# Layer norm tiles 4 to 7 turned by way of DRAM and VectorE instead of by TensorE

**Profiler page.** One profiled execution on the slowest core, in us unless ns is written; L12 is line 12 of the kernel. 1 busy time (PEld: TensorE's weight loads), 2 busy tenths in 40 slices (PEclk: granted clock), 3 DMA queues, 4 the chain that ended last, 5 costly groups with the idle time before them and its releaser, 6 DMA issues.

```text
span 519.7 us, 9072 instructions
## 1 busy us (share of the span) xinstructions
PE 506.5 (97%) x3428; PEld 412.3 (79%) x3428; DVE 254.8 (49%) x611; ACT 202.6 (39%) x394; POOL 221.2 (43%) x186
## 2 busy tenths in 40 slices
PE   7998999999999999999999999999999999999997
PEld 6777877777778788878777888788888888788886
DVE  3788734436352444545456666573436541832223
ACT  1778554455445235352535455453322120500000
POOL 3115552832345748584848587664504111000000
PEclk9899999999999999999999999999999999999999
DMA  9977979442223454353456999997647755776661
GB/s 175 180 170 157 214 141 232 77 130 82 80 84 128 130 148 140 104 141 102 141 135 144 284 277 297 250 295 272 256 106 227 195 173 158 226 251 202 191 209 45
DMA packets 189059, 90.30 MB, mean 174 GB/s; under 512 B 148120, under 2 KB 172952, under 8 KB 187288
## 3 DMA queue, kind: packets, MB, share of 16 engines
q1 hardware_dynamic: 174754, 75.28, 56.9%
q10 hardware_dynamic: 13462, 11.82, 7.4%
q0 software_dynamic: 800, 2.62, 1.3%
HBM read 70.12 MB, written 19.14 MB: 172 GB/s over the span
## 4 chain that ended last, share of the span: by engine, by line
PE 80%; DVE 7%; DMA 6%; issue 2%; SPq 2%; ACTq 1%; ACT 1%; POOL 1%; POOLq 0%; DVEq 0%
PE bank L915 69%; PE bank L989 3%; PE bank L1025 3%; DMA ln_sq<-ln_split 2%; PE bank L1004 2%; DMA tokT<-tok_split 1%; DMA qk_nat<-in_q 1%; ACTq L852 1%; DVE x L1481 1%; PE bank L952 1%; DVE turn_r L1436 1%; PE bank L921 1%; SPq L381 1%; DVE hs L1501 1%; DMA w_raw<-in_moe_w_ch 1%
## 5 line engine op out<-in xcount | busy, mean ns | idle before, releaser
L915 PE MATMUL bank<-w2s,hs 128*128 128x512 f32 x576 | 144.2, 396 | 1.7 <-DVE hs L1501 1.7
L915 PE MATMUL bank<-xT,w1s 128*128 128x512 f32 (+1 forms) x588 | 139.4, 383 | 0.0
L915 PEld LDWEIGHTS bank<-w2s,hs 128*128 128x128 f32 x576 | 105.8, 188 | 25.6 <-DVE hs L1501 3.6
L915 PEld LDWEIGHTS bank<-xT,w1s 128*128 128x128 f32 x588 | 106.6, 188 | 20.9 <-DVE xT L1415 0.2
L613 POOL TENSOR_TENSOR w1s<-w_raw,w1s 128x512 fp32r<-128x512 f32 x47 | 62.7, 1334 | 113.2 <-ACT w2s L745 113.1
L915 PE MATMUL bank<-zs,tokT 128*128 128x512 f32 x432 | 100.7, 390 | 0.2 <-DMA tokT<-tok_split 0.2
L915 PEld LDWEIGHTS bank<-zs,tokT 128*128 128x128 f32 x432 | 80.8, 188 | 18.1 <-DMA tokT<-tok_split 1.0
L615 POOL TENSOR_TENSOR w2s<-w_raw,w2s 128x512 fp32r<-128x512 f32 x48 | 68.9, 1436 | 0.0
L1501 DVE SCALAR_TENSOR_TENSOR hs<-bank,hs 128x512 fp32r<-128x512 f32 x48 | 33.0, 688 | 72.2 <-ACT hs L798 72.2
L798 ACT ACTIVATE hs<-bank 128x512 fp32r<-128x512 f32 x48 | 28.6, 595 | 60.0 <-PE bank L915 60.0
L669 POOL DMA_DIRECT2D out<-y_out x10 | 5.8, 578 | 96.8 <-DVE y_out L1552 96.8
(11 more groups left out here) (118 smaller groups left out, 538.1 us busy)
## 6 DMA issues: line engine op xcount, KB each, us to landing
w_raw<-in_moe_w_ch SPq DMA_DIRECT2D x96, 256.0 KB, 3.3
tokT<-tok_split SPq DMA_DIRECT2D x12, 1536.0 KB, 7.2
tok_split<-tokT ACTq DMA_DIRECT2D x12, 768.0 KB, 5.1
u_split<-u SPq DMA_DIRECT2D x11, 256.0 KB, 2.2
u_sq<-u_split SPq DMA_DIRECT2D x44, 64.0 KB, 2.4
vwin<-in_v SPq DMA_DIRECT2D x15, 176.0 KB
x_split<-x SPq DMA_DIRECT2D x10, 256.0 KB, 3.4
x_sq<-x_split SPq DMA_DIRECT2D x40, 64.0 KB, 3.8
```

The source lines that it names most:

```text
L915: mm = pe.matmul(dst, lhs(a), rhs(b), start=first and i == 0, stop=last and i == 2)
```

**Starting point.**

| what | value |
|---|---|
| time, median of 3 runs | 516.98 us (516.65 to 517.51) |
| profiled execution, its own time | 521.49 us |
| profiled execution, span | 519.7 us |
| PE busy | 506.5 us, 97% of the span |
| DVE, ACT, POOL busy | 254.8, 202.6, 221.2 us |
| granted PE clock | 0.997 |
| chain that ended last | PE 80%, DVE 7%, DMA 6% |
| DVE: `hs` low part, one (L1501) | 0.69 us |
| DVE: one tile transposed within squares (L1392) | 0.73 us |
| DVE: `xT` low part, one (L1415) | 0.68 us |
| DVE: `lowest_of`, eight instructions in a row | 0.9 us |
| ACT: `hs` high part, one (L798) | 0.60 us |
| ACT: `xT` high part, one (L756) | 0.59 us |
| ACT: `exponent`, four instructions (L709) | 1.25 us |
| ACT: both weight high parts of a step (L742, L745) | 1.2 us |
| POOL: both weight low parts of a step (L613, L615) | 2.6 us |

**Computes.**

```python
xn = (x - mu) / np.sqrt(var + 1e-06) * g_ln
ch = np.maximum(xn @ w_ch1, 0.0) @ w_ch2
x = x + ch
```

```python
theta = x @ w_theta
zr, zi = x * np.cos(theta), x * np.sin(theta)
y = einsum('ts,bsd->btd', w_tok_r, zr) + einsum('ts,bsd->btd', w_tok_i, zi)
u = x + y
out = u + np.maximum(u @ w_ch, 0.0)
```

**Patch.** Tiles 4 to 7 no longer go through PE. DVE centres them in steps 7, 8, 11 and 12, ACT stores each to DRAM at the end of that step and issues the four reads of its squares in the next one, and DVE transposes the squares into a buffer in SBUF in steps 9, 10, 13 and 14, where ACT and DVE then make the parts of `xT`. A read waits until the tile before it has been transposed, since both use one square buffer. The trips of the `x2` tiles are issued at other steps, and tile 0 of `x2` is now transposed by PE in step 17. Two waits of PE on `xT` go, and two waits are added for memory that is used again.

```diff
@@ -65,7 +65,7 @@
 
     tok_split = nc.dram_tensor("tok_split", [ST, P, 2 * 2 * ST * P], F32, kind="Internal").ap()
 
-    ln_split = nc.dram_tensor("ln_split", [CT, P, D], F32, kind="Internal").ap()
+    ln_split = nc.dram_tensor("ln_split", [2 * CT, P, D], F32, kind="Internal").ap()
     x2_split = nc.dram_tensor("x2_split", [TT, P, D], F32, kind="Internal").ap()
     u_split = nc.dram_tensor("u_split", [TT - 1, P, D], F32, kind="Internal").ap()
 
@@ -128,7 +128,8 @@
     prob = at("prob", [P, 2, GROUP, SCOLS], F32, XT + 79872)
 
 
-    ln_sq = at("ln_sq", [P, D], F32, LOW + 5 * 2048)
+    ln_sq = [at("ln_sq0", [P, D], F32, 26112 + 6144), at("ln_sq1", [P, D], F32, LOW + 5 * 2048)]
+    ln_flat = [at(f"ln_flat{i}", [P, D], F32, 26112 + 8192 + 2048 * i) for i in range(2)]
     x2_sq = [at("x2_sq0", [P, D], F32, LOW + 4 * 2048), at("x2_sq1", [P, D], F32, XT + 73728)]
     x2_sq += [at(f"x2_sq{i}", [P, D], F32, XT + 16384 + 2048 * (i - 1)) for i in range(2, 5)]
     u_sq = at("u_sq", [P, D], F32, XT + 16384)
@@ -219,7 +220,8 @@
 
     LEAD = N_GROUPS // B
     TURNED = LEAD + GROUPS
-    LN_STEPS = {9: CT, 10: CT + 1, 12: CT + 2, 13: CT + 3}
+    LN_CENTRES = {7: CT, 8: CT + 1, 11: CT + 2, 12: CT + 3}
+    LN_STEPS = {9: CT, 10: CT + 1, 13: CT + 2, 14: CT + 3}
 
     def beside(s):
 
@@ -275,7 +277,7 @@
 
     def by_trip(t):
 
-        return t < TT and t not in (CT, 2 * CT)
+        return t < TT and t % CT != 0
 
     def trips_before(t):
 
@@ -288,6 +290,10 @@
     def square(tile, sj):
 
         return tile[SQUARE * sj:SQUARE * (sj + 1), :].rearrange("p (k ti c) -> p k ti c", k=KD, c=SQUARE)
+
+    def ln_turned_to(n):
+
+        return ln_flat[n % 2] if CT <= n < 2 * CT else ln_bank(n)
 
     def ln_buf(n):
 
@@ -452,13 +458,11 @@
             def trip_x2(s):
 
                 c, q = s // FT, s % FT // BODY
-                if c == 1 and s % BODY == 1:
-                    store_x2(q)
-                    reload_x2(q)
-                if c == 2 and s % BODY == 3 and q < CT - 1:
-                    store_x2(CT + q + 1)
-                if c == 2 and s % BODY == 0 and q >= 1:
-                    reload_x2(CT + q)
+                t = CT * (c - 1) + q + 1
+                if c >= 1 and q < CT - 1 and s % BODY == 2:
+                    store_x2(t)
+                if c >= 1 and q < CT - 1 and s % BODY == 3:
+                    reload_x2(t)
 
             for s in range(5, 2 * FT):
                 load_w(s + 2, s % 2)
@@ -659,6 +663,7 @@
                 if s == FT - 1:
 
                     pool.wait_ge(th_hi, 1)
+                    pool.wait_ge(xT_lo, 2 * CT)
                     pool.tensor_tensor(th[:, 1], th_raw[:, :, :], th[:, 0].bitcast(F32), ALU.subtract).then_inc(th_lo, 1)
                 if r == 3 and c >= 1:
                     rotate(i - CT)
@@ -754,7 +759,7 @@
                 if c >= 2:
                     act.wait_ge(mm1_done, FT * (c - 1))
                 act.activation(xT[:, c % 2, 0, :, bass.ds(q * P, P)],
-                               ln_bank(n)[:, :].rearrange("p (k n) -> p k n", k=KD), ACT.Copy).then_inc(xT_hi, 1)
+                               ln_turned_to(n)[:, :].rearrange("p (k n) -> p k n", k=KD), ACT.Copy).then_inc(xT_hi, 1)
 
             def x2T_high(t):
                 act.wait_ge(x2_turned, t + 1)
@@ -796,6 +801,22 @@
                 if s >= 2:
                     act.wait_ge(mm2_done, s - 1)
                 act.activation(hs[:, s % 2, 0], h_bank(s)[:, :], ACT.Relu).then_inc(h_hi, 1)
+
+            def store_ln(n):
+
+                act.wait_ge(ln_centred, n + 1)
+                act.dma_start(ln_split[n - CT], ln_buf(n)).then_inc(ln_out, 16)
+
+            def reload_ln(n):
+
+                if n == CT:
+                    act.wait_ge(q_swapped, N_GROUPS - TURNED)
+                elif n == 2 * CT:
+                    act.wait_ge(x2_done, 1)
+                act.wait_ge(ln_turned, n)
+                act.wait_ge(ln_out, 16 * (n - CT + 1))
+                for sj in range(P // SQUARE):
+                    act.dma_start(square(ln_sq[n // CT - 1], sj), squares(ln_split[n - CT])[sj]).then_inc(ln_back, 16)
 
             xT_high(2, 2, 0)
             xT_high(3, 3, 0)
@@ -813,14 +834,19 @@
                     relu_high(s)
                 if s in SCALED_AT:
                     scale_q(SCALED_AT[s])
+                if s - 1 in LN_CENTRES:
+                    reload_ln(LN_CENTRES[s - 1])
                 if s in LN_STEPS:
                     xT_high(LN_STEPS[s], LN_STEPS[s] - CT, 1)
                 if beside(s) is not None:
                     exponent(beside(s))
                 if s >= 2:
                     w_high(s + 2, (s + 2) % 4)
+                if s in LN_CENTRES:
+                    store_ln(LN_CENTRES[s])
                 if s == FT - 2:
                     act.wait_ge(theta_in, 16)
+                    act.wait_ge(ln_turned, 2 * CT)
                     act.activation(th[:, 0], th_raw[:, :, :], ACT.Copy).then_inc(th_hi, 1)
 
             def tok_high(m, ri):
@@ -837,19 +863,6 @@
                 act.wait_ge(tok_lo, 2 * m + ri + 1)
                 act.dma_start(tok_split[m].rearrange("p (a c n) -> p a c n", a=2, c=2 * ST)[:, :, ST * ri:ST * (ri + 1)],
                               tokT[0][:, :, ST * ri:ST * (ri + 1)].bitcast(F32)).then_inc(tok_saved[ri], 16)
-
-            def store_ln(n):
-
-                act.wait_ge(ln_centred, n + 1)
-                act.dma_start(ln_split[n - 2 * CT], ln_buf(n)).then_inc(ln_out, 16)
-
-            def reload_ln(n):
-
-                act.wait_ge(x2_done, 1)
-                act.wait_ge(ln_turned, n)
-                act.wait_ge(ln_out, 16 * (n - 2 * CT + 1))
-                for sj in range(P // SQUARE):
-                    act.dma_start(square(ln_sq, sj), squares(ln_split[n - 2 * CT])[sj]).then_inc(ln_back, 16)
 
             for s in range(FT, STEPS):
                 c, i, r = s // FT, s // BODY, s % BODY
@@ -1010,8 +1023,6 @@
                 pe.wait_ge(p_kept, n + 1)
                 if 1 <= n < LEAD:
                     pe.wait_ge(attn_out, n)
-                if n >= LEAD and n - LEAD + 1 in LN_STEPS:
-                    pe.wait_ge(xT_lo, LN_STEPS[n - LEAD + 1] + 1)
                 if g == 0:
                     pe.wait_ge(v_in[i % 4], 128 * (i // 4 + 1))
                     if i < 5:
@@ -1058,16 +1069,9 @@
             def ln_turn(n):
 
                 pe.wait_ge(ln_centred, n + 1)
-                if n < CT:
-                    pe.wait_ge(lowest, GROUP * LEAD)
-                    if n == CT - 1:
-                        pe.wait_ge(xT_lo, 1)
-                else:
-
-                    pe.wait_ge(p_kept, N_GROUPS if n >= CT + 2 else LEAD + 9 + n - CT)
-                    if n == CT + 3:
-                        pe.wait_ge(attn_out, N_GROUPS)
-                    pe.wait_ge(xT_lo, n)
+                pe.wait_ge(lowest, GROUP * LEAD)
+                if n == CT - 1:
+                    pe.wait_ge(xT_lo, 1)
                 turn(ln_bank(n), lambda k: ln_buf(n)[:, k * P:(k + 1) * P]).then_inc(ln_turned, 1)
 
             def x2_turn(t):
@@ -1162,8 +1166,6 @@
                 if valued_at(s) is not None:
                     turn_p(valued_at(s))
                 hidden(s, 1)
-                if s in LN_STEPS:
-                    ln_turn(LN_STEPS[s])
                 if beside(s) is not None:
                     scores(beside(s))
                 project(s - 1, 0)
@@ -1175,8 +1177,8 @@
                 c, i, r = s // FT, s // BODY, s % BODY
                 hidden(s, 0)
                 hidden(s, 1)
-                if s == 2 * FT + 1:
-                    x2_turn(CT)
+                if r == 1 and not by_trip(i - CT):
+                    x2_turn(i - CT)
                 project(s - 1, 0)
                 project(s - 1, 1)
                 if r == 2:
@@ -1387,9 +1389,12 @@
 
             def ln_swap(n):
 
-                dve.wait_ge(ln_back, 64 * (n - 2 * CT + 1))
-                dve.wait_ge(x2T_lo, n - 2 * CT + 1)
-                dve.transpose(ln_bank(n)[:, :], ln_sq[:, :]).then_inc(ln_turned, 1)
+                dve.wait_ge(ln_back, 64 * (n - CT + 1))
+                if n >= 2 * CT:
+                    dve.wait_ge(x2T_lo, n - 2 * CT + 1)
+                elif n >= CT + 2:
+                    dve.wait_ge(xT_lo, n - 1)
+                dve.transpose(ln_turned_to(n)[:, :], ln_sq[n // CT - 1][:, :]).then_inc(ln_turned, 1)
 
             def x2_swap(t):
 
@@ -1412,7 +1417,7 @@
             def xT_low(n, q, c):
                 dve.wait_ge(xT_hi, n + 1)
                 at_q = bass.ds(q * P, P)
-                dve.tensor_tensor(xT[:, c % 2, 1, :, at_q], ln_bank(n)[:, :].rearrange("p (k n) -> p k n", k=KD),
+                dve.tensor_tensor(xT[:, c % 2, 1, :, at_q], ln_turned_to(n)[:, :].rearrange("p (k n) -> p k n", k=KD),
                                   xT[:, c % 2, 0, :, at_q].bitcast(F32), ALU.subtract).then_inc(xT_lo, 1)
 
             def x2T_low(t):
@@ -1506,17 +1511,18 @@
```

(9 more changed lines are left out.)

**Forecast.** PE, busy for 97% of the span, was taken to bound the kernel. From 516.98 us, less 2.0 saved, plus waits of 2.4 (step 9), 1.1 (step 13) and 0.1 (step 8), came 518.6 us, range 516.3 to 520.4.

**After the run.** Change in run time: +2.2%.

The changed kernel took 529.75 us (median of 4 runs, 524.37 to 530.45), the kernel before 517.22 us (516.65 to 517.51). The ratio is 1.0221, with a 95% interval from 1.0153 to 1.0289: slower, by 12.5 us between the medians and 11.4 us by the ratio, which is formed from means. The runs of the changed kernel lie 6 us apart. The three of about 530 us had a mean granted PE clock of 0.990 to 0.997, the one of 524.37 us had 1.0.

What follows compares the result with a forecast made beforehand.

Steps and rivals of the forecast that it cites:

- the main mechanism: On ACT: issuing the four reads of a tile holds it for 2.65 us, ahead of work that PE waits for.
- The gain of about 2.0 us: On PE: four turns of 0.44 us go, 1.76 us, and the 0.27 us wait for `xT` in step 12.
- The exponents of step 9: ACT's chain in step 9 ends at 132.4 us; PE wants the probabilities at 130.1 us and waits about 2.4 us.
- The reads of step 8: Step 8 was called near its limit and put at 0.1 us.
- The new turn of x2 tile 0: On PE in step 17, just ahead of a product that waited 0.70 us for `hs`: should cost about nothing.
- the wait ahead of step 15: In step 13 reads delay the weight copies; POOL ends 1.2 us later, PE comes 0.44 us sooner: 1.1 us more waiting.
- the x2 trips: The earlier trips of the `x2` tiles were called off the path, with no term in the sum.

**Why the prediction was wrong.**

The kernel was forecast to become 1.6 us slower, at 518.6 us with a range to 520.4. It took 529.75 us, 2.2% more than before. The direction and the main mechanism were right, the size was not.

**The main cause.** ACT issues the four DRAM reads of each of tiles 4 to 7 in its own list, 2.63 us a tile, in front of the exponents and the weight copies that PE wants next, and with them stand the waits that the reads need. PE then waits 0.33 us in step 9, 2.33 us in step 10 and 3.28 us ahead of step 15. With the layer norm part of the change alone the kernel is 1.5% slower than before (ratio 1.0149, 1.0078 to 1.0219) and has the same waits, the last of them at 2.64 us; with that part and the same reads and waits put into SP's list it takes 0.9983 (0.9945 to 1.0021) of the time before, and all three waits are gone. In the full change the same move takes the ratio from 1.0221 to 0.9994 (0.9955 to 1.0032). The Trainium skill, "Perfetto Trace Analysis", section 'What "DMA-bound" means', says that a DMA row on the issuing engine's sequencer track is descriptor generation and not data movement. The trace fits that: in step 9 four such rows fill 2.64 us in which ACT does nothing else, 0.66 us each, while the data land 2.6 to 3.5 us after each issue.

**Terms that held.** The gain of about 2.0 us from four turns of 0.44 us and a wait of 0.27 us was 2.1 us between steps 8 and 16 once the reads were on SP and nothing else stood in the way. The exponents of step 9 were forecast to make PE wait 2.4 us; it waited 2.33 (the terms listed for ACT and DVE add up to 8.0 us and not 8.1; from the start of `hs` to the end of the exponents it took 8.1). The reads of step 8 were put at 0.1 us of waiting and cost 0.33. The new turn of x2 tile 0 was to hide in a wait of 0.70 us; that wait became 0.25 us.

**The step that failed first: the wait ahead of step 15.** It was put at 1.1 us (0.9 by the forecast's own rows, since the weight copies had begun 4.25 and not 4.1 us after the first layer's end) and was 3.28 us, and 2.64 and 2.94 in two other kernels with the reads on ACT. The sum let the reads of tile 7 begin right after tile 6 was transposed, some 2 us after the high part of `hs`, with the squares of tile 6 and the store of tile 7 taken to be long landed. They began 4.4 us after it. DVE got the squares of tile 6 so late that it waited 1.81 us for them and ended the transposition 3.8 us after the start of `hs`; the store of tile 7, 7.8 us on its way, landed 0.5 us later still. Both had met the 1 MB load of w_theta: ACT, busy issuing the reads of tile 6, issued the last of them and the store only after SP had issued that load. With the reads on SP the reads and the store were issued ahead of the load and landed in at most 3.1 and in 2.6 us. With the load moved two steps later instead, and the reads still on ACT, the reads of tile 7 began on time, but issuing them then took 4.16 us instead of 2.63 and the wait was still 2.35 us. So both matter: what ACT waits for ahead of the reads, and how long the issuing takes beside a large load.

**The step that was missing: the clock.** A wait was priced at its own length. Behind the wait of 2.64 us ahead of step 15, with the layer norm part alone, the granted clock was 0.59 for 3 us and twelve products took 4.59 us instead of 2.88; behind the wait of 2.77 us at step 46 in the full change it was 0.50, and they took 4.39 us. That is 1.5 to 1.7 us on top of each such wait. It does not come behind every one: behind 3.28 us of waiting in the changed kernel's own trace the twelve products took 3.02 us. This goes with the scatter of the changed kernel, 524.37 us in the run with a mean clock of 1.0 and 529.4 to 530.45 in those with 0.990 to 0.997. But the mean of a run does not say where the clock fell: the trace of the kernel before has a fall of its own, to 0.66 between 12 and 15 us, with a mean of 0.997.

**The step that was left out: the x2 trips.** The change also issues the DRAM trips of the second block's tiles (x2) at other steps, and the forecast called them off the path. Alone they made the kernel 0.8% slower (ratio 1.0081, 1.0051 to 1.0112). In the changed kernel's trace PE waited 2.77 us for the weights of step 46, whose load SP issued at 352.8 us, behind 2.83 us of reads of x2 tile 7 and 3.90 us of reads of w_tok in one stretch. Before, the reads of tile 7 came behind those weights. With the x2 reads of the third chunk put back that wait was gone, and the time went to 526.82 us, ratio 1.0158 (1.0087 to 1.0229), which does not separate it from the full change. But the wait was 0.23 us with the trips moved alone, and absent with the full change and the layer norm reads on SP. The place of the reads alone does not make it. In the changed kernel that load was issued 0.3 us after the `hs` copy of step 44; in all of the traces just named, and before, it was issued ahead of that copy, by 0.7 to 3.2 us.

**What stays open.** How the 3.28 us divide between ACT's issuing and the late landings, which the move to SP takes away together; why moving the trips costs 0.8% alone and nothing measurable when SP issues the layer norm reads; whether the long wait at step 46 needs ACT's lateness; and how the loss of 11 to 12 us splits over clock and waits run by run, since only one execution of a kernel has a trace. In the traces the loss from step 6 to step 47 was 9.9 us. The waits and slow products named above, 0.33, 2.33, 3.28, 2.77 and 1.5 us, less the gain of 2.1, make 8.1 of them.

**What to carry to other kernels.**

Before a DMA is put into the list of a compute engine, price two things against the slack of what stands behind it in that list: the issuing itself (here 0.66 us for each read of squares) and every wait in front of it, the landing of a store or of the squares before it included, at the traffic of that moment and not at its median. If an idle sequencer such as SP's can issue it, the same detour may cost nothing. Where PE is to wait as long as here, add a case in which its clock is halved behind the wait: in four traces that happened behind four of nine waits of 2.3 to 3.3 us.

**What the runs showed of the hardware.**

- Issuing the same four reads of 64 KB took ACT 2.63 us, and 4.16 us when they coincided with a 1 MB load on another queue. In the third chunk of the changed kernel, with the DMA engines near fully busy, a group of four reads of w_tok of 96 KB each took SP up to 5.94 us to issue.
- A store of 256 KB landed in 7.2 to 7.8 us when issued 0.9 us after that load, in 3.8 us when the load came 4.8 us after it, and in 2.3 and 2.6 us when issued 1.9 us ahead of the load with the reads on SP. The last read of a tile's squares took 7.0 to 7.4 us behind the load.
- The granted clock fell to about half behind waits of PE of 2.34, 2.64, 2.77 and 2.94 us. It stayed full behind others: 2.33 us twice, 2.35 us twice, and 3.28 us.
